# Result matmuls of a pair in one run behind fourteen products, with the vector work that feeds them regrouped

## The diff under test

TensorE makes all fourteen products of a pair and then runs the 36 result matmuls of the pair before, where it ran 18 behind each seven. ACT rounds values 1 to 3 of a pair at the end of that pair, where it rounded values 2 and 3 in the next one, and DVE splits them there. In the first pair of a span DVE splits values 2 and 3 between the reads of the value products. GpSimd's sums for the next span begin after the first product of the span's second pair, where they waited for later products.

```diff
--- before.py
+++ after.py
@@ -356,12 +356,10 @@
 
                 pool.wait_ge(y_loaded, 16 * (span + 1))
                 if span > 0:
-                    pool.wait_ge(product_done, 2 * NOPS * (FP * (span - 1) + 1) + NOPS + 1)
+                    pool.wait_ge(product_done, 2 * NOPS * (FP * (span - 1) + 1) + 1)
                 nc.gpsimd.tensor_tensor(t1, b12, b11, ALU.subtract).then_inc(t_ready, 1)
                 nc.gpsimd.tensor_tensor(t3, b22, b12, ALU.subtract).then_inc(t_ready, 1)
                 pool.wait_ge(t_ready, 4 * span + 1)
-                if span > 0:
-                    pool.wait_ge(product_done, 2 * NOPS * (FP * (span - 1) + 2) + NOPS + 1)
                 nc.gpsimd.tensor_tensor(t2, b22, t1, ALU.subtract).then_inc(t_ready, 1)
                 pool.wait_ge(t_ready, 4 * span + 3)
                 nc.gpsimd.tensor_tensor(t4, b21, t2, ALU.subtract).then_inc(t_ready, 1)
@@ -481,12 +479,8 @@
                     n = FP * span + p
                     new_ops = p == FP - 1 and not last
                     copy_first_product(n, 0)
-                    if p > 0:
-                        round_a(n - 1, p - 1, 2)
                     act.wait_ge(product_done, 2 * NOPS * n + 3)
                     nc.scalar.activation(gates[:, 0, :], product(2), ACT.Sigmoid).then_inc(act_read, 1)
-                    if p > 0:
-                        round_a(n - 1, p - 1, 3)
                     for i in range(1, 4):
                         if p == 0 and not first:
                             round_a(n - 1, FP - 1, i)
@@ -503,7 +497,8 @@
                             round_op(span + 1, j)
                     round_a(n, p, 0)
                     if p < FP - 1 or last:
-                        round_a(n, p, 1)
+                        for i in range(1, 4):
+                            round_a(n, p, i)
                     if p == 0 and not first:
                         evacuate_z(span - 1)
 
@@ -539,8 +534,6 @@
             with act.Fori(1, SPANS - 1) as span:
                 moe2_span(span)
             moe2_span(SPANS - 1, last=True)
-            round_a(FP * SPANS - 1, FP - 1, 2)
-            round_a(FP * SPANS - 1, FP - 1, 3)
             act.wait_ge(z_stored, 16 * (SPANS - 1))
             for g in range(0, SPAN_GROUPS, 2):
                 act.wait_ge(z_bank_done, g + 1)
@@ -672,13 +666,14 @@
                         dve.wait_ge(y_done, FB1 * TILES)
                         for kt in range(KT // 2, KT):
                             nc.vector.tensor_copy(stage[:, kt, :], bank[kt][:, :]).then_inc(y_evac, 1)
-                    else:
-                        split_a(n - 1, (p - 1) % FP, 2)
-                        split_a(n - 1, (p - 1) % FP, 3)
                     dve.wait_ge(act_read, 3 * n + ACT_READ[7])
                     add_product(u2[:, :], first_product, n, 8)
+                    if late:
+                        split_a(n - 1, FP - 1, 2)
                     dve.wait_ge(product_done, 2 * NOPS * n + 10)
                     nc.vector.tensor_tensor(value[:, 0, :], gates[:, 0, :], product(9), ALU.mult).then_inc(dve_read, 1)
+                    if late:
+                        split_a(n - 1, FP - 1, 3)
                     add_product(u3[:, :], first_product, n, 10)
                     dve.wait_ge(dve_read, 11 * n + DVE_READ[10])
                     add_product(value[:, 1, :], u3, n, 11)
@@ -689,7 +684,8 @@
                         split_a(n, p, 0)
                         multiply(n, 2)
                         multiply(n, 3)
-                        split_a(n, p, 1)
+                        for i in range(1, 4):
+                            split_a(n, p, i)
 
             def split_first_x(g):
                 dve.wait_ge(x_hi_ready, g + 1)
@@ -712,8 +708,6 @@
             with dve.Fori(1, SPANS - 1) as span:
                 moe2_span(span)
             moe2_span(SPANS - 1, last=True)
-            split_a(FP * SPANS - 1, FP - 1, 2)
-            split_a(FP * SPANS - 1, FP - 1, 3)
             dve.wait_ge(z_stored, 16 * (SPANS - 1))
             for g in range(1, SPAN_GROUPS, 2):
                 dve.wait_ge(z_bank_done, g + 1)
@@ -887,11 +881,11 @@
                             make_product(span, p, NOPS * w + j, first)
                             if first and p == 0 and w == 0 and j == 4:
                                 y_block(TILES - 1, FB1 - 1)
-                        for k in range(6 * w, 6 * w + 6):
-                            if p > 0:
-                                z_part(span, p - 1, k, first)
-                            elif not first:
-                                z_part(span - 1, FP - 1, k, isinstance(span, int) and span == 1)
+                    for k in range(12):
+                        if p > 0:
+                            z_part(span, p - 1, k, first)
+                        elif not first:
+                            z_part(span - 1, FP - 1, k, isinstance(span, int) and span == 1)
 
             pe.wait_ge(id_ready, 1)
 
```

## What the kernel has to compute

```python
def _moe2_ref(x, w_gate, w_val, w_out):      # x: 4608 x 512, d_ff = 1536
    gate = 1.0 / (1.0 + np.exp(-(x @ w_gate)))
    val = x @ w_val
    return (gate * val @ w_out).astype(np.float32)
```

## Where the time went without the edit

| | |
|---|---|
| time, median of 3 runs | 1700.73 us (1700.6 to 1700.94) |
| the profiled execution: its own time, its span | 1700.63 us, 1698.8 us |
| PE busy | 1683.0 us, 99% |
| DVE busy | 819.2 us, 48% |
| ACT busy | 505.6 us, 30% |
| POOL busy | 306.8 us, 18% |
| chain that ended last | PE 98%, DVE 1% |
| granted TensorE clock | 1.0 over the span |

### Its profile

The page is one execution under the profiler, slowest core; times in us unless marked ns, Lnnn a source line. Parts: engine busy times, 40 slices in busy tenths (PEclk is TensorE's granted clock), DMA queues, the critical chain, the costliest instruction groups (busy, mean ns, idle before and its releaser), DMA issues.

```text
span 1698.8 us, 26246 instructions
## 1 busy us (share of the span) xinstructions
PE 1683.0 (99%) x10248; PEld 1472.6 (87%) x10248; DVE 819.2 (48%) x1368; ACT 505.6 (30%) x885; POOL 306.8 (18%) x244
## 2 busy tenths in 40 slices
PE   7999999999999999999999999999999999999999
PEld 6888888888888888888889999999999999999998
DVE  6456555655555464544344434444434444344434
ACT  4433332333332332323331232232232224123222
POOL 4343222322223220001111021020011002102000
PEclk9999999999999999999999999999999999999999
DMA  9124333332323231001276455445446444543541
GB/s 359 32 94 155 116 120 105 119 108 101 120 99 119 97 127 36 25 0 62 87 270 244 145 197 211 162 172 218 173 145 233 173 160 183 206 172 142 199 173 37
DMA packets 42097, 241.86 MB, mean 142 GB/s; under 512 B 4032, under 2 KB 4032, under 8 KB 30656
## 3 DMA queue, kind: packets, MB, share of 16 engines
q1 hardware_dynamic: 41472, 240.14, 39.0%
q10 hardware_dynamic: 576, 1.05, 0.2%
HBM read 193.99 MB, written 47.19 MB: 142 GB/s over the span
## 4 chain that ended last, share of the span: by engine, by line
PE 98%; DVE 1%; ACT 0%; DMA 0%; issue 0%; DVEq 0%
PE banks L770 64%; PE banks L857 31%; PE banks L751 1%; PE banks L731 1%; PE banks L738 1%; DMA qk_in<-in_qk 0%; PE banks L792 0%; DVE probs L570 0%; DVE rowsum L563 0%; ACT expd L385 0%; DVE rowsum_eps L565 0%; DVE expd L557 0%; DVE rowmax L555 0%; ACT x_hi L512 0%; DVE value L621 0%
## 5 line engine op out<-in xcount | busy, mean ns | idle before, releaser
L857 PE MATMUL banks<-x_op,ring 128*128 128x384 f32 x3024 | 540.1, 336 | 0.6 <-ACT first_product L456 0.5
L857 PEld LDWEIGHTS banks<-x_op,ring 128*128 128x128 f32 x3024 | 528.5, 188 | 8.5 <-ACT first_product L456 1.1
L770 PE MATMUL banks<-act_hi,weights 128*128 128x512 f32 x1152 | 358.4, 392 | 0.0
L770 PE MATMUL banks<-x_hi,weights 128*128 128x512 f32 x1136 | 354.8, 393 | 0.7 <-DVE act L601 0.7
L770 PE MATMUL banks<-wo,a_ring 128*128 128x512 f32 x1296 | 308.0, 391 | 0.0
L770 PEld LDWEIGHTS banks<-wo,a_ring 128*128 128x128 f32 x1296 | 242.3, 188 | 48.0
L770 PEld LDWEIGHTS banks<-act_hi,weights 128*128 128x128 f32 x1152 | 213.9, 188 | 43.2
L615 DVE TENSOR_TENSOR u<-first_product,banks 128x384 f32<-128x384 f32 x144 | 79.8, 554 | 355.7 <-PE banks L857 354.5
L770 PEld LDWEIGHTS banks<-x_hi,weights 128*128 128x128 f32 x1136 | 210.0, 188 | 45.6 <-DVE act L601 0.9
L770 PE MATMUL banks<-act_lo,weights 128*128 128x512 f32 x576 | 224.6, 390 | 0.0
L770 PE MATMUL banks<-x_lo,weights 128*128 128x512 f32 x568 | 221.6, 390 | 0.0
(11 more groups left out here) (63 smaller groups left out, 1042.8 us busy)
## 6 DMA issues: line engine op xcount, KB each, us to landing
ring<-gv_scratch SPq DMA_DIRECT2D x72, 1792.0 KB, 7.3
gv_scratch<-prep_parts SPq DMA_DIRECT2D x24, 896.0 KB, 4.3
qk_in<-in_qk SPq DMA_DIRECT2D x36, 512.0 KB, 5.1
y_scratch<-stage SPq DMA_DIRECT2D x9, 1024.0 KB, 5.0
y_in<-y_scratch SPq DMA_DIRECT2D x6, 1536.0 KB, 6.8
raw<-in_w SPq DMA_DIRECT2D x16, 512.0 KB, 12.9
v_rows<-in_v SPq DMA_DIRECT2D x32, 256.0 KB, 2.7
out<-z_rows SPq DMA_DIRECT2D x5, 1536.0 KB, 11.2
```

What stands on the lines that cost most here:

```text
L770: last = nc.tensor.matmul(dst, stationary, moving, start=start and j == 0, stop=stop and j == 2)
L857: last = nc.tensor.matmul(dst, w_parts[:, a, :], x_parts[:, b, :], start=BEGINS[j] and k == 0 and i == 0, stop=k == KH - 1 and i == 2, ski ...
```

## Timing with the edit

New time over old: 1.0018, so close to no change.

| | kernel before | changed kernel |
|---|---|---|
| time, median | 1700.46 us (1700.20 to 1700.94, 13 runs) | 1702.77 us (1702.28 to 1705.81, 13 runs) |
| ratio to before | | 1.0018, 95% interval 1.0010 to 1.0026 |
| the profiled execution: its own time, its span | 1700.63 us, 1698.8 us | 1704.36 us, 1702.6 us |
| mean granted TensorE clock of the span | 1.000 | 0.999 |

The change made the kernel slower by about 2.3 us (0.14% by the medians; the ratio's interval lies wholly above 1). The changed kernel scatters more than the kernel before: seven executions with a mean clock of 1.000 took 1702.28 to 1702.77 us, and six at 0.999 or 0.998 took 1703.92 to 1705.81 us. The profiled execution is one of the latter.

A forecast was written before the change was run, and what follows sets the result against it. TensorE was taken to bound the gated layer, busy for 99% of the span. Terms of -2.3 and +1.2 us gave about -1.1 us, hence 1699.7 us, range 1697.6 to 1702.8.

The forecast's parts named there:

- the sum: Over the gated layer: -2.3 us from return trips plus 1.2 us in first pairs, about -1.1 us.
- let DVE and ACT catch up: The pause of 18 result matmuls behind the gate half let DVE and ACT catch up; ordinary pairs should just absorb its loss.
- return trip between products and result matmuls: One TensorE switch to result matmuls and back per pair, 0.065 us; removing 35 gives 2.3 us back.
- first pairs of the later spans: Value products meet banks still being read: 0.25 us in each of 5 spans, 1.2 us lost.
- The rival that was named: Each of 36 pairs waits some 0.15 us between gate and value half; about 1705 us; chance of slower 0.16.

## Looking back

### Why the prediction was wrong

The prediction was 1699.7 us, by a sum of 2.3 us gained and 1.2 us lost, and so a gain of 1.1 us; the changed kernel takes 1702.77 us, a loss of 2.3 us. That the measured time lies inside the range, by 0.03 us of its upper end at 1702.8, is luck: nothing in the sum stood for what happened, and six of thirteen executions lie above the range.

**The main cause.** Each pair but the very first had a pause between its gate products and its value products, in which TensorE ran 18 result matmuls for 4.1 us. In the second pair of the gated layer that pause also covered a load of weights that lands late, once: it is issued behind the store and the load of activations, at 885.39 us, and takes 11.71 us. Without the pause TensorE waits 2.93 us for those weights, and the products behind begin 3.23 us late. With that one load issued earlier, the changed kernel took 1699.28 us; with the pause put back in that one pair and the rest of the change kept, 1699.59 us. So 3.2 to 3.5 us of the median hang on this wait. The kernel before did not gain from the early load (1700.46 against 1700.58 us).

The wait costs more in some executions. In the profiled one the granted clock behind it is 0.50 (1.2 GHz), so that the next 42 matmuls take 8.71 us instead of 7.31. It is one of six with a mean clock below 1.000, which took 1703.92 to 1705.81 us. The other seven, the median among them, took 1702.28 to 1702.77 us at a mean clock of 1.000, some 3.2 us above the kernel with the early load, about as much as the products begin late; none of them was traced. Why the clock falls in some executions and not in others stays open.

**The step that failed.** The prediction said that the pause "let DVE and ACT catch up". It asked whether DVE and ACT could do without the pause and did not ask the DMA queue, whose share in the sum it put at nothing without a reason; what the queue cost was the 3.2 us above. And it read the pause in the steady part alone, where the weights land in 7.3 us in the median. At the head of the layer the queue also carries the tail of the layer before. The kernel before showed it: there the products follow the 18 matmuls after 4.31 us instead of the 4.11 to 4.13 us of every later pause, and TensorE's weight load ahead of them waits 0.42 us.

**A second one-off.** This too the sum put at nothing. The very first pair has no result matmuls behind it. All four roundings at its end therefore stand in front of ACT's copy of the next pair's first product, and TensorE waits 1.37 us for that. With two of them moved behind the copy again, on top of the early load, the kernel took 1698.43 instead of 1699.28 us, 0.85 us less. Without the early load the same edit gained nothing: TensorE only came to the missing weights sooner, stood 3.91 us, ran the next 42 matmuls in 9.69 us, and the kernel took 1704.87 us, with a mean clock below 1.000 in each of its nine executions.

**What was right.** A return trip between products and result matmuls was priced at 0.065 us and 35 trips at 2.3 us. Ordinary pairs went from 22.86 to 22.79 us, 0.07 us each. With both one-offs removed the kernel was 2.15 us faster than before. That is about twice the 1.1 us of the sum: the gain was priced rightly, what the first pairs of the spans lose was priced too high, and 0.34 us came from a wait in the third pair of the kernel before that the sum did not have.

**What was mis-sized.** The first pairs of the later spans were priced at 0.25 us each, 1.2 us in all, over the 0.17 us that they lost already. The changed kernel's gaps there are 0.18 and 0.15 us; its products take 14.90 us against 14.59 us in an ordinary pair. So the loss grew by about 0.31 - 0.17 = 0.14 us a span, at most 0.7 us for the five.

**The rival that was named.** It said that each pair would wait some 0.15 us where the gate half meets the value half, which gave about 1705 us. It fell: ordinary pairs are shorter, and the profile shows no such wait in them. The kernel did get slower, but by another way, and that some executions come near 1705 us is chance.

The Trainium skill, page "TensorE: Matmul & The Clock Gate", section "HAM oscillation — how this bites in real kernels", says that a wait for DMA between matmuls can throttle TensorE again, so that the work behind it starts at the half clock. The trace of the profiled execution agrees: the granted clock was 0.50 from 897.2 to 899.0 us, behind 3 us in which TensorE had been busy for 0.11 us.

### What to carry to other kernels

A block of work that seems only to separate two others may also be the cover of a transfer. Before it is moved, look at what each engine and each DMA queue does under it, and look at its first occurrence by itself, since there the queue still carries the stage before. A distance that is a little longer than all its later fellows (4.31 us against 4.12) told here of a wait that was almost laid bare. And a gain that is spread over many pairs, 2.15 us here, was lost at one point, which issuing one load earlier repairs.

### What the runs showed of the hardware

In the changed kernel TensorE waits 1.37 us for ACT and then, with 30 matmuls between, 2.93 us for weights. Taking the first wait out made the second one 3.91 us long, and the kernel slower in the median (1704.87 us against 1702.77): the mean granted clock was then below 1.000 in nine executions of nine, and before in six of thirteen. Of the two profiled executions, the one with the wait of 3.91 us ran the 42 matmuls behind it in 9.69 us and the other, with 1.37 and 2.93 us, in 8.71 us; at the full clock they take 7.31 us. Behind the wait of 1.37 us by itself the granted clock stayed at 1.00 (888.0 to 894.2 us).

While the late load was under way, the DMA engines were full (share 1.03) at 440 GB/s, from 894.2 to 897.2 us. The Trainium skill, page "DMA: Bandwidth & Descriptors", section "Where 436 GB/s comes from", gives 435 GB/s as the ceiling of the fabric, and says that for transfers between HBM and SBUF a lower limit binds, of about 358 GB/s for each core. The measured 440 GB/s lie about 1% above the first; the second did not bind here, where one core was at work, and the measurement decides.

One of DVE's splits, which read two operands in SBUF, took longer beside GpSimd's work. In the kernel before, the first split of a span's first pair lay beside GpSimd's last operand; in the changed kernel GpSimd has finished by then. The two timelines, before and after:

```profile
1276.96 1.84 POOL L370 TENSOR_TENSOR x_op<-y_in,x_op 128x768 fp32r<-128x768 f32 x1
...
1277.75 1.47 DVE L626 TENSOR_TENSOR a_ring<-value,a_ring 128x384 fp32r<-128x384 f32 x1
```

```profile
1277.49 1.84 POOL L368 TENSOR_TENSOR x_op<-y_in,x_op 128x768 fp32r<-128x768 f32 x1
...
1282.35 0.55 DVE L619 TENSOR_TENSOR a_ring<-value,a_ring 128x384 fp32r<-128x384 f32 x1
```

The same split takes 1.47 us in one and 0.55 in the other. In the kernel before it takes 1.40 to 1.47 us in each of the five later spans, and in the changed kernel no split takes more than 0.56 us. That this split alone sets the first pair's loss was not shown: the loss is still there, and grew, with the short split.
